# Attention steps of a fused attention and two routed feed-forward layers: the first two block rows of a pair in one step, other work behind the probabilities, q and k loaded a pair earlier

## Chip, cores and metric

One NeuronCore of a Trainium2 chip. The metric is the device time of one execution in microseconds (us), from first to last instruction and what lies around them. Of the engines, PE is TensorE, ACT is ScalarE, DVE is VectorE, POOL is GpSimd, and SP issues most of the DMA transfers.

## What is computed

Attention over B x H = 4 x 8 heads with S = 576 rows and D = 64 columns, mixed with a memory read-out, and then two routed feed-forward layers on the 2304 x 512 result. The change is in the attention alone.

```python
scores = scale * np.matmul(q, k.transpose(0, 1, 3, 2))
scores = np.where(causal, -1000000000.0, scores)
scores = scores - scores.max(-1, keepdims=True)
a = np.exp(scores)
a /= a.sum(-1, keepdims=True) + 1e-09
local = np.matmul(a, v)
...
mem_ret = np.einsum('bhsd,bhde->bhse', q_p, M_prev)
mem_norm = np.einsum('bhsd,bhd->bhs', q_p, z_prev)[..., None] + 1e-06
mem_out = mem_ret / mem_norm
...
return (g * mem_out + (1 - g) * local).astype(np.float32)
```

`q_p` is phi(q) = max(q, 0) + min(exp(q), 1). All of it is in float32. The routed layers choose one of eight experts for each row and add or store its two-matrix product.

## The kernel before

The five engines run programs of their own, written out by hand, which meet only at semaphores. The attention goes over 16 pairs of heads (p = 0 to 15). A head's 576 rows are NT = 5 block rows of 128 (the last one of 64, and both heads of the pair share one tile there). One step s handles one block row i of one pair, so a pair has five steps, and `divmod(s, NT)` gives pair and block row. Since the attention is causal, block row i needs i + 1 blocks of columns.

PE's order in a step s is: the scores of step s, with the causal mask added by a matmul (`scores`, `scores_last`; results in one of two halves of the PSUM tensor pS); work that some steps carry in addition; the transposes of the probabilities of step s - 2 (`turn_probs`); the product with v for step s - 3 (`values`, into out_ps). The additional work of a pair is the turn of q and k of the next pair (`turn`: eight transposes and two small ones), the memory product of the pair before (`memory`), and the output turn of the pair before (`turn_out`, which transposes oT, the values as kept in SBUF).

Turns, memory product, probabilities and output turn share three PSUM banks, the ring. `ring_jobs` lists all jobs in PE's order; job m takes bank m mod 3, and must wait until what job m - 3 wrote there has been copied out (`wait_bank`). Who copies: ACT the probabilities (`keep_probs`, into pT, semaphore pkept) and q (`keep_q`, q_kept); DVE k and the small turn (`keep_turned`, turned_kept), the memory product (`keep_memory`, mem_kept) and the output turn (`keep_local`, loc_kept).

The other steps that matter: DVE takes the maximum of a step's scores (maxed), ACT the exponentials with their sums (exped), each exponential an ACTIVATE with a small read of its accumulator. DVE's `keep_out` copies out_ps into oT (out_kept), once for the four full block rows and once for the last one (`last`); `scale_local` makes the factors for the local part by a chain of four small instructions, in which each waits for the one before; `make_phi` and POOL's rphi make phi(q). POOL adds the two parts (`added`).

SP's queue is in program order too: a wait in it holds all that is behind. In each pair it asks for q and k of pair p + 2 once pair p has been turned, for the memory operands (mem_done), for v (valued), and issues stores of x_mid and parts of the first experts' weights. q, k and v have two buffers each.

Of the kernel before, what the change touches and what calls it, by code (L numbers as in the profile page):

```python
# [5 lines left out]
def attention_and_two_routed_ffns(  # L6
# [21 lines left out]
    ALU = mybir.AluOpType  # L28
# [44 lines left out]
    with ctx:  # L73
# [246 lines left out]
        STEPS = NP * NT  # L320

        def prob_jobs(i):

            if i < 2:
                return [(None, 0, i + 1)]
            if i < NT - 1:
                return [(0, 0, i + 1), (1, 0, i + 1)]
            return [(None, 0, NT - 1), (None, NT - 1, NT)]

        JOBS_BEFORE = [0]  # L330
        for i in range(NT):
            JOBS_BEFORE.append(JOBS_BEFORE[-1] + len(prob_jobs(i)))
        PJ = JOBS_BEFORE[NT]
        EXPS = 2 * (NT - 1) + 1

        def prob_job(p, i, j):
            return p * PJ + JOBS_BEFORE[i] + j

        def exps_to(p, i, h):

            return p * EXPS + (2 * i + h + 1 if i < NT - 1 else EXPS)

        def turns_at(s):
            return s // NT + 1 if s % NT == 2 and s // NT + 1 < NP else None

        def mem_at(s):
            if s == STEPS:
                return NP - 1
            return s // NT - 1 if s % NT == 3 and 0 < s // NT < NP else None

        def out_at(s):
            if s == STEPS + 3:
                return NP - 1
            return s // NT - 1 if s % NT == 4 and 0 < s // NT < NP else None

        ring_jobs = [("turn", 0, part) for part in range(3)]
        for s in range(STEPS + 4):
            if turns_at(s) is not None:
                ring_jobs += [("turn", turns_at(s), part) for part in range(3)]
# [4 lines left out]
            if 2 <= s < STEPS + 2:  # L364
                p, i = divmod(s - 2, NT)
                ring_jobs += [("prob", p, (i, j)) for j in range(len(prob_jobs(i)))]
# [46 lines left out]
        def _(sp):  # L413
# [15 lines left out]

            load_v(0)  # L430
            load_qk(1)
# [10 lines left out]
            load_mz(0)  # L442

# [183 lines left out]
        def _(act):  # L627
# [17 lines left out]
            def keep_probs(p, i):  # L645
                for j, (hd, first, end) in enumerate(prob_jobs(i)):

                    act.wait_ge(pturned, prob_job(p, i, j) + 1)
                    width = (end - first) * P * (2 if hd is None and i < NT - 1 else 1)
                    at = (hd or 0) * (i + 1) * P + first * P  # L650
                    r = P if first < NT - 1 else ST
                    nc.scalar.copy(pT[0:r, (p * NT + i) % 2, at:at + width],  # L652
                                   bank("prob", p, (i, j))[0:r, 0:width]).then_inc(pkept, 1)
# [10 lines left out]
            for s in range(STEPS + 2):  # L664
                if turns_at(s) is not None:
# [8 lines left out]
                act.wait_ge(maxed, s + 1)  # L674
                if i < NT - 1:
                    for h in range(2):
                        at = prob_at[i] + h * KW[i]
                        nc.scalar.activation(probs[:, at:at + KW[i]], score_ps[s % 2][:, h, 0:KW[i]], ACT.Exp,  # L678
# [698 lines left out]
```

## Time and profile before

| | |
|---|---|
| median of 3 runs (lowest to highest) | 843.03 us (841.33 to 844.32) |
| the profiled execution: its own time | 844.47 us |
| the profiled execution: span, first to last instruction | 842.7 us |
| PE busy in the span | 727.1 us, 86% |
| PE weight loads | 504.1 us, 60% |
| DVE, ACT, POOL busy | 262.4, 261.1, 139.0 us |
| chain that ended last | PE 77%, DMA 7%, DVE 6% |
| attention | PE's first turn at 7.36, last output turn at 256.79 |
| mean granted clock of PE | 0.927 |

Times in the trace are microseconds from the span's start. A PE instruction's end is modelled, and matmuls are pipelined, so differences between starts tell more than busy times. A float32 matmul of the scores, values or memory product is two instructions (x4 stands for two of them), a transpose is one. The trace of a pair repeats with little change through the attention.

### The profile page before, as it was taken

What the parts mean: (1) busy time and instruction counts of PE and PEld (TensorE: products, weight loads), DVE (VectorE), ACT (ScalarE), POOL (GpSimd) and SP (SyncE); (2) the same over time, 40 slices, a digit from 0 to 9 for tenths busy, and PEclk for the clock granted to TensorE, in tenths of its full rate; (3) what the DMA queues carried; (4) which work ended last, traced back from release to release, by engine and by line L of the source; (5) the groups of instructions that cost most, each with busy time, mean ns of one, the idle gap of its engine ahead of it and who ended that gap; (6) DMA issues with size and microseconds to landing.
All of it is one profiled execution on the core that took longest, in us unless ns stands there. A gap on an engine that the chain in (4) does not pass through costs nothing.

```text
span 842.7 us, 13965 instructions
## 1 busy us (share of the span) xinstructions
PE 727.1 (86%) x5110; PEld 504.1 (60%) x5111; DVE 262.4 (31%) x684; ACT 261.1 (31%) x711; POOL 139.0 (16%) x144
## 2 busy tenths in 40 slices
PE   6999999999998927687876048999999999999994
PEld 3666666666663324454554046867777776868672
DVE  3677576776762370212112250100000000001010
ACT  4656556666564501222222201111111111111110
POOL 3122122211210020212122000111111111111110
PEclk9999999999998967988889557999999999999998
DMA  5245556466416000587824321111018751000100
GB/s 117 46 107 163 136 147 187 100 179 160 110 58 228 1 4 3 204 324 293 331 85 182 113 115 38 37 37 37 25 54 329 289 194 37 30 32 32 37 25 12
DMA packets 103434, 97.77 MB, mean 116 GB/s; under 512 B 71576, under 2 KB 76248, under 8 KB 103392
## 3 DMA queue, kind: packets, MB, share of 16 engines
q1 hardware_dynamic: 96640, 86.62, 32.2%
q0 software_dynamic: 5344, 10.55, 4.0%
q8 instruction: 26, 0.43, 0.2%
q10 hardware_dynamic: 1408, 0.04, 0.1%
q14 instruction: 16, 0.13, 0.0%
HBM read 89.78 MB, written 11.90 MB: 121 GB/s over the span
## 4 chain that ended last, share of the span: by engine, by line
PE 77%; DMA 7%; DVE 6%; SPq 4%; issue 4%; ACT 1%; POOLq 0%; POOL 0%; DVEq 0%
PE out_ps L1295 17%; PE pS L1282 14%; PE out_ps L1143 6%; PE out_ps L1326 5%; PE pS L1087 5%; PE ring L1282 5%; DMA probs<-x_mid,next_ids 4%; PE ring L1117 4%; PE pS L1225 2%; PE ring L1253 2%; DMA w<-in_k_dram 2%; PE ring L1069 2%; PE pS L1103 2%; PE ring L1154 2%; PE pS L1248 2%
## 5 line engine op out<-in xcount | busy, mean ns | idle before, releaser
L1295 PE MATMUL out_ps<-w,probs 128*128 128x512 f32 x352 | 154.7, 592 | 0.0
L1282 PEld LDWEIGHTS pS<-probs,w 128*128 128x128 f32 x1056 | 123.8, 195 | 11.5 <-issue 10.1
L1282 PE MATMUL pS<-probs,w 128*128 128x128 f32 x1056 | 124.0, 278 | 1.0 <-ACT probs L710 1.0
L1295 PEld LDWEIGHTS out_ps<-w,probs 128*128 128x128 f32 x352 | 65.2, 190 | 73.7 <-issue 73.7
L746 ACT ACTIVATE probs<-pS 128x256 f32<-128x256 f32 x66 | 25.3, 383 | 236.1 <-PE pS L1282 236.1
L652 ACT COPY pT<-ring 128x512 f32<-128x512 f32 (+3 forms) x128 | 59.7, 493 | 69.0 <-PE ring L1117 56.7
L1045 DVE TENSOR_SCALAR pT<-out_ps,this_gate 128x512 f32<-128x512 f32 x22 | 16.5, 750 | 191.1 <-PE out_ps L1295 191.1
L572 POOL DMA_INDIRECT probs<-x_mid,next_ids x34 | 34.1, 1002 | 223.3 <-PE ring L1253 131.5
L678 ACT ACTIVATE probs<-pS,nmax 128x128 f32<-128x128 f32 (+3 forms) x128 | 66.4, 528 | 2.3 <-DVE nmax L863 2.3
L863 DVE TENSOR_REDUCE nmax<-pS 128x2 f32<-128x256 f32 (+1 forms) x64 | 52.6, 821 | 41.0 <-PE pS L1091 41.0
L1143 PE MATMUL out_ps<-pT,w 128*64 128x128 f32 (+2 forms) x960 | 64.2, 265 | 0.8 <-DVE w L853 0.8
L1143 PEld LDWEIGHTS out_ps<-pT,w 128*64 128x64 f32 (+1 forms) x960 | 45.5, 136 | 15.8 <-issue 11.4
L1087 PE MATMUL pS<-w 64*128 64x128 f32 (+3 forms) x256 | 53.4, 495 | 0.7 <-DVE w L780 0.7
L1253 PE MATMUL ring<-ident,probs 128*128 128x128 f32 x136 | 23.1, 296 | 35.3 <-DMA probs<-x_mid,next_ids 26.5
L1117 PE MATMUL ring<-ident,probs 128*128 128x128 f32 x320 | 49.4, 276 | 1.9 <-DVE t_both L834 1.0
L577 POOL DMA_INDIRECT out_dram<-pT,this_ids x22 | 22.4, 1017 | 148.3 <-issue 121.6
L555 POOL TENSOR_SCALAR rphi<-w 128x576 f32<-128x576 f32 x16 | 26.3, 1645 | 118.7 <-DVE w L780 118.7
L710 ACT COPY probs<-ring 128x512 f32<-128x512 f32 (+1 forms) x34 | 17.5, 516 | 83.8 <-PE ring L1253 82.6
L1326 PE MATMUL out_ps<-w,probs 128*64 128x512 f32 x160 | 41.4, 664 | 2.0 <-ACT probs L736 1.2
L1282 PE MATMUL ring<-probs,w 128*128 128x128 f32 x352 | 42.9, 275 | 0.0
L1306 PE MATMUL pS<-w,probs 128*64 128x256 f32 x320 | 40.4, 404 | 1.3 <-ACT probs L710 1.3
L1282 PEld LDWEIGHTS ring<-probs,w 128*128 128x128 f32 x352 | 41.1, 192 | 0.0
(193 smaller groups left out, 833.1 us busy)
## 6 DMA issues: line engine op xcount, KB each, us to landing
w<-in_moe_w_dram SPq DMA_DIRECT2D x128, 512.0 KB, 6.8
w<-in_q_dram SPq DMA_DIRECT2D x32, 128.0 KB, 4.8
w<-in_k_dram SPq DMA_DIRECT2D x32, 128.0 KB, 4.0
w<-in_v_dram SPq DMA_DIRECT2D x32, 128.0 KB, 2.4
x_mid<-x SPq DMA_DIRECT2D x8, 512.0 KB, 3.3
probs<-x_mid,next_ids POOLq DMA_INDIRECT x34, 3.3
w<-in_q_dram SPq DMA_DIRECT2D x16, 32.0 KB, 4.6
w<-in_k_dram SPq DMA_DIRECT2D x16, 32.0 KB, 4.1
```

Of the source, the lines that this page charges most:

```text
L572: pool.indirect_dma_start(out=xrow[0:UNIT[l], :], out_offset=None, in_=x_mid[:, :], in_offset=bass.IndirectOffsetOnAxis(ap=which, axis=0), ...
L652: nc.scalar.copy(pT[0:r, (p * NT + i) % 2, at:at + width], bank("prob", p, (i, j))[0:r, 0:width]).then_inc(pkept, 1)
L678: nc.scalar.activation(probs[:, at:at + KW[i]], score_ps[s % 2][:, h, 0:KW[i]], ACT.Exp, bias=nmax[:, p % 2, i, h:h + 1], accum_out=den[:, ...
L863: nc.vector.tensor_reduce(nmax[:, p % 2, i, :], score_ps[s % 2][:, :, 0:KW[i]], X, ALU.max, negate=True).then_inc(maxed, 1)
L1087: nc.tensor.matmul(dst[:, h, 0:KW[i]], qT[p % 2][d, i * P:(i + 1) * P], kT[p % 2][d, 0:KW[i]], start=True, stop=False)
L1117: last = nc.tensor.transpose(dst[:, n * P:(n + 1) * P], probs[:, at:at + P], ident[:, :])
L1143: last = nc.tensor.matmul(dst, raw[p % 2][2][0:k, kb, d], src[0:k, at:at + n], start=kb == 0, stop=kb == i)
L1253: last = nc.tensor.transpose(xt_ps[:, c * U:(c + 1) * U], xrow[:, c * P:(c + 1) * P], ident[0:U, 0:U])
L1282: last = nc.tensor.matmul(h_ps[f // 2][:, f % 2 * U:(f % 2 + 1) * U], w1_sb[n][:, c, f * P:(f + 1) * P], xT[:, c, :], start=c == 0, stop=c ...
L1295: last = nc.tensor.matmul(y_ps[:, :], hT[:, f, :], w2_sb[n][:, f, :], start=f == 0, stop=f == FC - 1)
L1306: last = nc.tensor.matmul(h0_ps[g][a * M:(a + 1) * M, :], xT[:, c, 0:M], w1_sb[n][:, c, a * HF + g * HQ:a * HF + (g + 1) * HQ], start=c == ...
L1326: last = nc.tensor.matmul(y_ps[a * M:(a + 1) * M, :], hT0[:, f, a * M:(a + 1) * M], w2_sb[n][:, a * (FC // 2) + f, :], start=f == 0, stop= ...
```

## The change

A pair now has four steps, NS = NT - 1. Step t = 0 handles block rows 0 and 1 together (`ROWS`): their scores stand side by side in the same half of pS, one matmul for each head adds both masks, two maxima and four exponentials follow, the six blocks of transposed probabilities go to two banks of three, one for each head, and in `values` the block of v that both rows use meets both in one matmul of 256 columns. Turn, memory product and output turn come behind `turn_probs` in a step, and ACT's and DVE's orders follow suit: ACT's exponentials come ahead of `keep_q` and `exp_q`, DVE does `keep_memory` ahead of `scale_local` and the last rows' `keep_out`. SP asks for q and k of pair p + 3 after the turn of pair p + 1, and v for pair p + 1 where it asked for p + 2 (the same event, the values of pair p - 1).

```diff
-        STEPS = NP * NT
+        NS = NT - 1
+        STEPS = NP * NS
+        ROWS = [(0, 1)] + [(i,) for i in range(2, NT)]
...
+            if t < NS - 1:
+                blocks = [(i, kb) for i in ROWS[t] for kb in range(i + 1)]
+                return [(h, blocks) for h in range(2)]
+            return [(None, [(NT - 1, kb) for kb in range(NT - 1)]), (None, [(NT - 1, NT - 1)])]
...
         def turns_at(s):
-            return s // NT + 1 if s % NT == 2 and s // NT + 1 < NP else None
+            return s // NS + 1 if s % NS == 1 and s // NS + 1 < NP else None
...
-            return s // NT - 1 if s % NT == 3 and 0 < s // NT < NP else None
+            return s // NS - 1 if s % NS == 2 and 0 < s // NS < NP else None
...
-            return s // NT - 1 if s % NT == 4 and 0 < s // NT < NP else None
+            return s // NS - 1 if s % NS == 3 and 0 < s // NS < NP else None
...
         for s in range(STEPS + 4):
+            if 2 <= s < STEPS + 2:
+                p, t = divmod(s - 2, NS)
+                ring_jobs += [("prob", p, (t, j)) for j in range(2)]
             if turns_at(s) is not None:
...
             load_qk(0)
 
+            load_qk(1)
             load_v(0)
-            load_qk(1)
             load_v(1)
...
             load_mz(0)
+            sp.wait_ge(turned, 3)
+            load_qk(2)
...
-                if p + 2 < NP:
-                    sp.wait_ge(turned, 3 * p + 3)
-                    load_qk(p + 2)
+                if p + 3 < NP:
+                    sp.wait_ge(turned, 3 * (p + 1) + 3)
+                    load_qk(p + 3)
...
-                if p + 2 < NP:
-                    sp.wait_ge(valued, 2 * p + 2)
-                    load_v(p + 2)
+                if 1 <= p and p + 1 < NP:
+                    sp.wait_ge(valued, 2 * p)
+                    load_v(p + 1)
...
+                act.wait_ge(maxed, s + 1)
+                if t < NS - 1:
+                    for h in range(2):
+                        for n, i in enumerate(ROWS[t]):
+                            at = prob_at[i] + h * KW[i]
+                            src = score_ps[s % 2][:, h, n * P:n * P + KW[i]]
...
                 if turns_at(s) is not None:
                     keep_q(turns_at(s))
-                if s >= 2:
-                    keep_probs(*divmod(s - 2, NT))
-                p, i = divmod(s, NT)
-                if p == NP:
-                    continue
-                if i == 3 and p + 1 < NP:
+                if t == 2 and p + 1 < NP:
                     exp_q(p + 1)
...
                 if turns_at(s) is not None:
                     keep_turned(turns_at(s))
-                if i == 2 and p:
+                if t == 1 and p:
+                    keep_out(p - 1, False)
+                if mem_at(s) is not None:
+                    keep_memory(mem_at(s))
+                if t == 2 and p:
                     scale_local(p - 1)
                     keep_out(p - 1, True)
-                if mem_at(s) is not None:
-                    keep_memory(mem_at(s))
-                if i == 4 and p + 1 < NP:
+                if out_at(s) is not None:
+                    keep_local(out_at(s))
+                if t == 3 and p + 1 < NP:
                     make_phi(p + 1)
...
+                for n, i in enumerate(ROWS[t]):
+                    for h in range(2):
+                        d = slice(h * D, (h + 1) * D)
+                        nc.tensor.matmul(dst[:, h, n * P:n * P + KW[i]], qT[p % 2][d, i * P:(i + 1) * P], kT[p % 2][d, 0:KW[i]],
+                                         start=n == 0, stop=False)
...
+                        if t == 0:
+                            at, n = h * 3 * P + 2 * P * kb, 2 * P if kb == 0 else P
+                            dst = out_ps[d, kb * P:2 * P]
...
+                if back:
+                    turn_probs(*back, 0)
+                if p < NP and t == NS - 1:
+                    scores_last(s, 1)
+                if back:
+                    turn_probs(*back, 1)
                 if turns_at(s) is not None:
                     turn(turns_at(s))
                 if mem_at(s) is not None:
                     memory(mem_at(s))
                 if out_at(s) is not None:
                     turn_out(out_at(s))
-                if back:
-                    for j in range(len(prob_jobs(back[1]))):
-                        turn_probs(*back, j)
-                        if j == 0 and p < NP and i == NT - 1:
-                            scores_last(s, 1)
```

What this does to the order is shown at three places. A number behind a name is that of the ring's bank, and in brackets are the semaphores that the instruction waits for.

First, PE at the turn of the next pair. Before, the turn (L1069, and the small one L1072) follows the scores, and the transposed probabilities of the first block row (L1117) come behind it:

```order
L1087 MATMUL pS<-w 128x384
L1091 MATMUL pS<-causal,identb 128x128 x2
L1069 MATMUL ring2<-ident,w 128x128 [waits pkept,qk_loaded1]
L1069 MATMUL ring2<-ident,w 128x128 x3
L1069 MATMUL ring0<-ident,w 128x128 [waits pkept]
L1069 MATMUL ring0<-ident,w 128x128 x3
L1072 MATMUL ring1<-ident,w 128x64 [waits pkept]
L1072 MATMUL ring1<-ident,w 128x64
L1117 MATMUL ring2<-ident,probs 128x128 [waits q_kept,exped]
L1117 MATMUL ring2<-ident,probs 128x128
L1143 MATMUL out_ps<-pT,w 64x64 [waits pkept,out_kept]
```

Now, with the last block row's probabilities (L1128) ahead of the turn (L1075, L1078) and the third row's values (L1155) behind it:

```order
L1102 MATMUL pS<-causal,identb 128x128 x2
L1128 MATMUL ring0<-ident,probs 128x128 [waits loc_kept,exped]
L1128 MATMUL ring0<-ident,probs 128x128 x3
L1128 MATMUL ring1<-ident,probs 64x128 [waits pkept,exped]
L1075 MATMUL ring2<-ident,w 128x128 [waits pkept,qk_loaded1]
L1075 MATMUL ring2<-ident,w 128x128 x3
L1075 MATMUL ring0<-ident,w 128x128 [waits pkept]
L1075 MATMUL ring0<-ident,w 128x128 x3
L1078 MATMUL ring1<-ident,w 128x64 [waits pkept]
L1078 MATMUL ring1<-ident,w 128x64
L1155 MATMUL out_ps<-pT,w 64x128 [waits pkept]
```

The turn's second part now takes ring0, which the last block row's probabilities filled five transposes earlier; before, its banks had been filled in earlier steps.

Second, PE from the last row's second half of scores on. Now the output turn (L1176) stands behind these transposes, and behind it the merged values and the merged scores (L1094, L1098):

```order
L1114 MATMUL pS<-w 64x288 x2
L1117 MATMUL pS<-causal_last,identb 128x64
L1128 MATMUL ring1<-ident,probs 128x128 [waits mem_kept,exped]
L1128 MATMUL ring1<-ident,probs 128x128 x2
L1176 MATMUL ring2<-ident,w 128x128 [waits mem_kept,out_kept]
L1176 MATMUL ring2<-ident,w 128x128 x3
L1176 MATMUL ring0<-ident,w 128x128 [waits pkept]
L1155 MATMUL out_ps<-pT,w 64x256 [waits pkept,out_kept,v_loaded1]
L1155 MATMUL out_ps<-pT,w 64x256
L1155 MATMUL out_ps<-pT,w 64x128 x2
L1094 MATMUL pS<-w 128x128 [waits turned_kept,q_kept,exped]
L1094 MATMUL pS<-w 128x128
```

Before, the output turn (L1164) stood ahead of both, right behind the first half:

```order
L1143 MATMUL out_ps<-pT,w 64x128 [waits pkept,out_kept,v_loaded1]
L1143 MATMUL out_ps<-pT,w 64x128
L1103 MATMUL pS<-w 64x288 [waits exped]
L1103 MATMUL pS<-w 64x288
L1164 MATMUL ring0<-ident,w 128x128 [waits mem_kept,out_kept]
L1164 MATMUL ring0<-ident,w 128x128 x3
L1164 MATMUL ring1<-ident,w 128x128 [waits mem_kept]
L1117 MATMUL ring2<-ident,probs 128x128 [waits pkept,exped]
L1117 MATMUL ring2<-ident,probs 128x128 x2
L1103 MATMUL pS<-w 64x288 x2
```

It moved by one half of scores and two blocks of transposes relative to the scores, while the wait for out_kept, which it had, now is for a copy made later.

Third, DVE in the step of the memory product. Before, the factors of the local part (c_loc) and the last rows' copy (L853) came ahead of the maximum (L863) and the memory's part (c_mem):

```order
L815 COPY den<-den 64x1 [waits exped]
L816 TENSOR_SCALAR c_loc<-den 128x10 [waits mix_chain]
L817 RECIPROCAL c_loc<-c_loc 128x10 [waits mix_chain]
L818 TENSOR_TENSOR c_loc<-c_loc,gtab 128x10 [waits mix_chain]
L853 COPY w<-out_ps 128x64 [waits valued,mix_chain]
L863 TENSOR_REDUCE nmax<-pS 128x2 [waits scored]
L826 TENSOR_SCALAR c_mem<-ring0 128x6 [waits mem_done]
L826 TENSOR_SCALAR c_mem<-ring1 128x4 [waits mem_done]
L828 RECIPROCAL c_mem<-c_mem 128x10 [waits mix_chain]
L829 TENSOR_TENSOR c_mem<-c_mem,gtab 128x10 [waits mix_chain]
L834 TENSOR_TENSOR t_both<-ring0,c_mem 128x384 [waits added,mix_chain]
L834 TENSOR_TENSOR t_both<-ring1,c_mem 128x256
```

Now they come behind it:

```order
L830 TENSOR_SCALAR c_mem<-ring1 128x6 [waits mem_done]
L830 TENSOR_SCALAR c_mem<-ring2 128x4 [waits mem_done]
L832 RECIPROCAL c_mem<-c_mem 128x10 [waits mix_chain]
L833 TENSOR_TENSOR c_mem<-c_mem,gtab 128x10 [waits mix_chain]
L838 TENSOR_TENSOR t_both<-ring1,c_mem 128x384 [waits added,mix_chain]
L838 TENSOR_TENSOR t_both<-ring2,c_mem 128x256
L819 COPY den<-den 64x1 [waits exped]
L820 TENSOR_SCALAR c_loc<-den 128x10 [waits mix_chain]
L821 RECIPROCAL c_loc<-c_loc 128x10 [waits mix_chain]
L822 TENSOR_TENSOR c_loc<-c_loc,gtab 128x10 [waits mix_chain]
L857 COPY w<-out_ps 128x64 [waits valued,mix_chain]
L870 TENSOR_REDUCE nmax<-pS 128x1 [waits scored]
```

The copy that PE's output turn waits for (L857) is now the last link of one chain that begins with the memory product.

## Rows read from the trace of the kernel before

**Rows 1.** The page's first line.

```profile
span 842.7 us, 13965 instructions
```

**Rows 2.** Timeline of PE over one pair: start us, us, engine, line, operation.

```profile
135.81 0.33 PE L1072 MATMUL ring<-ident,w 64*128 64x64 f32 x2
136.21 0.41 PE L1117 MATMUL ring<-ident,probs 128*128 128x128 f32 x2
136.56 0.95 PE L1143 MATMUL out_ps<-pT,w 128*64 128x64 f32 x20
137.43 1.13 PE L1087 MATMUL pS<-w 64*128 64x512 f32 x4
...
139.79 0.60 PE L1117 MATMUL ring<-ident,probs 128*128 128x128 f32 x4
140.32 0.44 PE L1143 MATMUL out_ps<-pT,w 128*64 128x128 f32 x4
140.69 0.70 PE L1103 MATMUL pS<-w 64*64 64x288 f32 x4
...
142.37 0.70 PE L1103 MATMUL pS<-w 64*64 64x288 f32 x4
...
143.50 0.66 PE L1143 MATMUL out_ps<-pT,w 128*64 128x128 f32 x8
144.09 0.49 PE L1087 MATMUL pS<-w 64*128 64x128 f32 x4
...
144.63 1.04 PE L1117 MATMUL ring<-ident,probs 128*128 128x128 f32 x8
...
146.41 0.70 PE L1087 MATMUL pS<-w 64*128 64x256 f32 x4
...
147.17 0.72 PE L1122 MATMUL ring<-ident,probs 128*128 128x128 f32 x5
...
149.81 1.04 PE L1069 MATMUL ring<-ident,w 128*128 128x128 f32 x8
```

**Rows 3.** Windows, turn to turn: us, PE, PEld, DVE, ACT, POOL busy, clock, DMA.

```profile
134.84:149.81 14.97, 14.90 (x145) 10.11 (x144) 10.50 (x23) 9.66 (x28) 3.23 (x2) 1.00 0.64 171
...
72.92:89.60 16.68, 15.07 (x145) 10.11 (x143) 11.45 (x24) 9.66 (x28) 3.22 (x2) 1.00 0.60 155
```

**Rows 4.** Waits, 20 to 300 us: total, times, longest us.

```profile
PEld ring L1069 <- DMA w<-in_k_dram: 2.6, 3, 1.7
```

**Rows 5.** Timeline of SP's issues, 72 to 90 us.

```profile
84.47 1.39 SPq L418 DMA_DIRECT2D w<-in_k_dram  x1
```

**Rows 6.** Timeline of ACT in the same pair as rows 2.

```profile
135.48 0.58 ACT L658 COPY w<-ring 128x512 f32<-128x512 f32 x1 [0.99 <-PE ring L1069]
...
145.28 1.07 ACT L652 COPY pT<-ring 128x512 f32<-128x512 f32 x2 [0.41 <-PE ring L1117]
```

**Rows 7.** The page's groups of instructions: busy us, mean ns, idle before.

```profile
L1143 PEld LDWEIGHTS out_ps<-pT,w 128*64 128x64 f32 (+1 forms) x960 | 45.5, 136 | 15.8 <-issue 11.4
...
L1117 PE MATMUL ring<-ident,probs 128*128 128x128 f32 x320 | 49.4, 276 | 1.9 <-DVE t_both L834 1.0
```

**Rows 8.** Windows for line 678 on ACT alone: us, busy, clock, DMA.

```profile
146.20:147.10 0.90, 0.82 (x4) 1.00 1.33 260
148.40:149.50 1.10, 1.02 (x4) 1.00 0.15 29
```

**Rows 9.** Timeline of DVE in the same pair.

```profile
136.91 0.15 DVE L815 COPY den<-den 64x1 f32<-64x1 f32 x1
...
138.21 0.23 DVE L853 COPY w<-out_ps 128x64 f32<-128x64 f32 x1
...
139.96 0.22 DVE L826 TENSOR_SCALAR c_mem<-ring 128x6 f32<-128x6 f32 x2
...
140.67 0.89 DVE L834 TENSOR_TENSOR t_both<-ring,c_mem 128x384 f32<-128x384 f32 x2
```

**Rows 10.** Timeline of the first pair's turn.

```profile
7.36 1.94 PE L1069 MATMUL ring<-ident,w 128*128 128x128 f32 x8 [7.36 <-DMA w<-in_k_dram]
```

More of the change, by code:

```diff
@@ L643, in exp_q, with keep_probs @@
                 nc.scalar.activation(phi[p % 2][:, 0:S], qT[p % 2], ACT.Exp).then_inc(phi_exp, 1)
[L645 to L653, printed above, removed]
+            def keep_probs(p, t):
+                for j, (hd, blocks) in enumerate(prob_jobs(t)):
+                    act.wait_ge(pturned, prob_job(p, t, j) + 1)
+                    width = len(blocks) * P
+                    at = (hd or 0) * width if hd is not None else j * (NT - 1) * P
+                    r = ST if (hd, j) == (None, 1) else P
+                    nc.scalar.copy(pT[0:r, (p * NS + t) % 2, at:at + width],
+                                   bank("prob", p, (t, j))[0:r, 0:width]).then_inc(pkept, 1)
             def keep_q(p):
@@ L1107, in scores_last, with turn_probs, values @@
                                      start=False, stop=True).then_inc(scored, 1)
-            def turn_probs(p, i, j):
-                hd, first, end = prob_jobs(i)[j]
-                pe.wait_ge(exped, exps_to(p, i, 1 if hd is None else hd))
-                wait_bank("prob", p, (i, j))
-                dst = bank("prob", p, (i, j))
-                if i < NT - 1:
-                    for n, (h, kb) in enumerate((h, kb) for h in ((0, 1) if hd is None else (hd,)) for kb in range(first, end)):
-                        at = prob_at[i] + h * KW[i] + kb * P
-                        last = nc.tensor.transpose(dst[:, n * P:(n + 1) * P], probs[:, at:at + P], ident[:, :])
-                else:
-                    for n, kb in enumerate(range(first, end)):
-                        r = P if kb < NT - 1 else ST
-                        at = prob_at[i] + kb * P
-                        last = nc.tensor.transpose(dst[0:r, n * P:(n + 1) * P], probs[:, at:at + r], ident[:, :])
+            def turn_probs(p, t, j):
+                hd, blocks = prob_jobs(t)[j]
+                pe.wait_ge(exped, exps_to(p, t, 1 if hd is None else hd))
+                wait_bank("prob", p, (t, j))
+                dst = bank("prob", p, (t, j))
+                for n, (i, kb) in enumerate(blocks):
+                    r = ST if kb == NT - 1 else P
+                    at = prob_at[i] + (hd or 0) * KW[i] + kb * P
+                    last = nc.tensor.transpose(dst[0:r, n * P:(n + 1) * P], probs[:, at:at + r], ident[:, :])
                 last.then_inc(pturned, 1)
-            def values(p, i):
-                if i == 0:
+            def values(p, t):
+                if t == 0:
                     pe.wait_ge(v_loaded[p % 2], (p // 2 + 1) * 16 * 3)
@@ L1170, in _ @@
             for s in range(STEPS + 4):
-                p, i = divmod(s, NT)
-                back = divmod(s - 2, NT) if 2 <= s < STEPS + 2 else None
-                if p < NP and i < NT - 1:
+                p, t = divmod(s, NS)
+                back = divmod(s - 2, NS) if 2 <= s < STEPS + 2 else None
+                if p < NP and t < NS - 1:
                     scores(s)
```

104 lines of the change are left out of this document (49 added, 55 removed).

## The prediction

> **What bounds the kernel now.** I read the page first, for the span [rows 1], then TensorE's timeline over one pair of heads in the attention's steady part [rows 2], then the windows from one pair's first turn to the next [rows 3]. The reader is to see two things. A pair takes 14.97 us, and PE is busy for 14.90 of them [rows 3]. "Busy" hides waits, since a matmul's record is longer than its pitch, so I work from start to start: a transpose's record is 276 ns long [rows 7], but eight of them take 1.04 us (149.81) [rows 2], a pitch of 0.11. By these pitches PE streams nearly without a hole, and ScalarE (9.66 us) and VectorE (10.50 us) have slack on average [rows 3]. So in steady pairs PE's order of work is the bound, and a wait on another engine costs only if it ends after PE gets there. The one larger loss is in the windows: the pair from 72.92 takes 16.68 us [rows 3], and the table of waits shows PE's weight loads waiting 3 times, 2.6 us in all, for k of a coming pair [rows 4]. In that pair SP issues k's last part at 84.47 [rows 5], and the turn begins only at 89.60, where the window ends.
>
> **The change, PE's work.** One pair, all from [rows 2] unless said.
> 1. Values. First row 140.32 to 140.69, 0.37; second 143.50 to 144.09, 0.59; together 0.96. Merged there are as many instructions as in the second alone, four of them twice as wide; the two heads run side by side, so that adds two pitches of 0.11: 0.80. Saved 0.16.
> 2. Scores. 144.09 to 144.63 is 0.54, 146.41 to 147.17 is 0.76: 1.30. Merged: the same columns, two masks of double width instead of four. I take 1.28. Saved 0.02; bounds 0 and 0.06 (half of four masks).
> 3. Seams. Four transposes and the step to values take 0.53 (139.79 to 140.32), that is 4 x 0.11 and 0.09 for the change of shape. Before, five transposing blocks run into values; after, only the turn, the memory product, the output turn and one block of probabilities do, and the turn's change back to probabilities is gone. Two seams fewer: 0.19 saved. Bounds 0.09 and 0.28, since the trace has no memory product that runs into values.
> Work saved: 0.37 a pair.
> 4. The old wait. The small turn at 135.81 would be followed at 135.81 + 0.22 + 0.09 = 136.12; the first row's transposes start at 136.21, because their bank waits for ScalarE's copy of q: 135.48 + 0.58 = 136.06, and 0.15 later PE starts [rows 6]. With the slower first pitch after a wait (0.03) that is 0.12 a pair. After the change this copy is two steps old when its bank is wanted, so it goes.
>
> A rule of the Trainium skill would price point 1 higher. The row first: eight value instructions take 0.59, though eight of their weight loads at a mean of 136 ns are 1.09 [rows 7], so loads run under the streaming. "TensorE: Matmul & The Clock Gate" (Part 3, what overlaps and what doesn't) says that a weight load overlaps running matmuls only when its row group differs; these have the same rows. By that rule the four loads that vanish would give another 0.54 a pair, 8 to 9 us in all. The row contradicts it.
>
> **The waits that come.** Both are bank waits, and both follow from the new order.
> 5. The turn now stands right behind the last row's two banks of transposed probabilities. Its first bank is free, its second is the one just filled. Let those transposes begin at T. The fourth starts at T + 0.33 and is out 0.27 later; ScalarE starts 0.04 behind it (144.63 + 0.33 + 0.27, and the copy at 145.28 [rows 6]); the copy of 512 columns takes 0.58; PE follows in 0.15: T + 1.37. Unhindered, five transposes and the first four of the turn end at T + 0.99. Stall 0.38, and 0.03 for the first pitch: 0.41 a pair. It needs ScalarE free at T + 0.64. Ahead of it stand four exponentials in a row: two records of the first block row fill 0.82 and of the second 1.02 us [rows 8]; less two overlaps of 0.1, 1.63 in all. They start when the copies of the step before end. With those transposes beginning at U, the copies end at U + 0.64 + 2 x 0.48 = U + 1.6 (two take 1.07 with 0.1 of overlap and tail [rows 6]), the exponentials at U + 3.24. T is U + 1.78 (144.63 to 146.41, eight transposes and values of the third row) + 0.98 (its scores: 0.76 and 0.22 for 128 columns more) = U + 2.76, so the copy is wanted at U + 3.40. ScalarE is free 0.16 before. Cover, but thin.
> 6. The output turn now follows the memory product by one step, and VectorE's work between them is a chain: reduction of the memory's norms (139.96 to 140.67, of which 0.07 can be done earlier: 0.64), two products into t_mem (0.89, next start 0.08 before its end: 0.81), then scale_local, which before was done ahead of the memory (136.91 to 138.21: 1.30), and the copy of the last rows into oT (0.23) [rows 9]. With 0.04 before and 0.15 behind: 3.17 us after the memory product is out. PE's way from there: values of the last row (136.56 to 137.43, 0.87), the half of the last row's scores with three transposes (142.37 to 143.50 is 1.13 with the mask; 1.09 without it), the other half with mask and three transposes (1.13 less a seam of 0.09), and it starts 0.07 before the product is out. Sum 2.93. Stall 0.24. Bounds: 0 if the chain is 0.24 shorter; 0.33 if the memory product's seam is free.
> Queued behind PE in both waits are the values of the step and the next scores; VectorE and ScalarE have nothing then that is late. The order of values, keep_out and the next maximum costs nothing: the maximum of the last row is taken some 0.2 late, and its exponential is wanted a step later.
> Net per pair: -0.37 - 0.12 + 0.41 + 0.24 = +0.16. Some 14 pairs carry the waits: +2.2. The first and the last pair have no such turn or output turn and keep their 0.37 each: -0.7. Together +1.5.
>
> **The loads.** q and k for a pair are now asked for two turns ahead, some 30 us instead of 15 less the wait for values, v, store and weight parts; the copy buffer is free at that point since it was just turned. SP issues as many transfers a pair as before. The queue is moved past the waits for turned, memory and values; v is asked for at the same event as before, now behind q, k and the memory operands, and is wanted more than 10 us later. So the 2.6 us [rows 4] go: -2.6; bounds 0 and -2.6. The weight parts go out a pair earlier, which nothing waits for.
>
> Sum: +1.5 - 2.6 = -1.1 against the span of 842.7 [rows 1], 841.6. The profiled time of that execution, 844.47, is 1.4 over the median of the runs, 843.03; the forecast for the median is 843.0 - 1.1 = **841.9 us**. What follows the attention is untouched and shifts with it.
>
> **Rivals.**
> - B, the new waits do not bite. If both vanish, a pair takes 0.49 less: 16 x 0.49 = 7.8, and 2.6: 832.6. If only one does: 14 x 0.41 or 14 x 0.24 off the forecast, 836.2 or 838.5. For it speaks the slack on ScalarE and VectorE; against it, that both are chains of latencies which [rows 6, 9] give in full.
> - C, slower: ScalarE's four exponentials run past the point where the last row's copy is wanted. The cover is 0.16; beyond it each 0.1 us late adds 0.1 to the turn's wait in 14 pairs. 0.5 late beyond the cover is +7.0: 848.9. It decides from 0.26 late beyond the cover (over 845.6). Against it: the maxima are small and the copies of [rows 6] have their data in time.
> - D, the change in the loads does nothing, since transfers of weights or stores still delay them: +1.5 alone, 844.5.
> - E, the clock. "TensorE: Matmul & The Clock Gate" (a second failure mode, cycling through PSUM banks) says that small idles between groups can let the clock drop. The mechanism here would be the 0.4 us wait in front of the turn in each pair. Eight turning transposes take 1.94 at the lower level in the first pair [rows 10] and 1.04 at the upper [rows 2]; that block alone, 14 times, is +12.6: 854. The windows give a granted clock of 1.00 over the pair that held a wait of 1.5 us [rows 3], so hardly.
>
> **Chances.** Forecast A 0.50, with a range of its own from 840 to 844 (seams and the wait on VectorE at their bounds). B 0.20, C 0.13, D 0.12, E 0.02, something else 0.03. For 8 in 10 the range reaches through B with one wait and through part of C: 836.5 to 846.5. About 0.3%, 2.5 us, is what a measurement of this kernel can tell from no change. Faster than 840.5: B and a quarter of A, 0.33. Slower than 845.6: most of C, E, half of the rest, and a part of D where run and estimate scatter: 0.18. Same: 0.49.
>
> **What would show it.** In the profile after: a pair of about 15.1 us from turn to turn, alike in all pairs, with none for k; PE starting the turn's second bank 0.38 late behind the 512-column copy; the output turn 0.24 late behind the oT copy. Step 1 is right if merged values take 0.80, step 2 if merged scores take 1.28. A pair near 14.5 us makes me wrong by B; a copy that starts right behind an exponential, instead of 0.04 behind the transposes, by C; a load waiting on k by D.

## The result and the profile after

| | before | changed |
|---|---|---|
| median of 6 runs (lowest to highest) | 843.67 us (841.33 to 845.33) | 829.62 us (828.76 to 829.86) |
| profiled execution: span | 842.7 us | 827.9 us |
| first turn to last output turn | 7.36 to 256.79 | 7.39 to 242.71 |
| a steady pair, turn to turn | 14.97 us | 14.36 us |
| mean granted clock of PE | 0.927 | 0.926 |

The ratio is 0.9833, with a 95% interval from 0.9816 to 0.985: 14.1 us faster. The forecast of 841.9 us and its range from 836.5 to 846.5 both missed; the case is nearer to rival B, though only one of its two waits stayed away. What follows the attention takes as long as before: 842.7 - 256.79 = 585.9 us, now 827.9 - 242.71 = 585.2.

PE's timeline over a pair of the changed kernel, in the columns of [rows 2]:

```profile
139.98 0.72 PE L1128 MATMUL ring<-ident,probs 128*128 128x128 f32 x5
140.53 1.39 PE L1075 MATMUL ring<-ident,w 128*128 128x128 f32 x8
141.85 0.34 PE L1078 MATMUL ring<-ident,w 64*128 64x64 f32 x2
142.11 1.09 PE L1155 MATMUL out_ps<-pT,w 128*64 128x128 f32 x16
...
146.20 0.89 PE L1155 MATMUL out_ps<-pT,w 128*64 128x64 f32 x18
146.83 0.45 PE L1114 MATMUL pS<-w 64*64 64x288 f32 x1
146.92 0.23 PE L1155 MATMUL out_ps<-pT,w 64*64 64x64 f32 x2
...
147.56 0.54 PE L1128 MATMUL ring<-ident,probs 128*128 128x128 f32 x3
...
148.71 0.53 PE L1128 MATMUL ring<-ident,probs 128*128 128x128 f32 x3
149.07 0.71 PE L1176 MATMUL ring<-ident,w 128*128 128x128 f32 x5
149.71 0.87 PE L1155 MATMUL out_ps<-pT,w 128*64 128x256 f32 x8
150.51 0.93 PE L1094 MATMUL pS<-w 64*128 64x128 f32 x8
151.37 0.39 PE L1098 MATMUL pS<-causal,identb 128*128 128x256 bf16 x2
151.59 1.04 PE L1128 MATMUL ring<-ident,probs 128*128 128x128 f32 x8
```

Read starts, not lengths. The merged values take 149.71 to 150.51, 0.80; the merged scores 150.51 to 151.59, 1.08, of which the eight matmuls ahead of the masks are 0.86. The output turn starts 0.36 after three transposes (148.71 to 149.07), which is their own pace: it doesn't wait. The turn (140.53 to 141.85) takes 1.32 for eight transposes that took 0.97 before, also by starts (134.84 [rows 3] to 135.81 [rows 2]): here is the wait that was forecast, 0.35.

The window from that turn to the next, in the columns of [rows 3], and, from the table of waits from 10 to 250 us, the row of the turn:

```profile
140.53:154.89 14.36, 14.23 (x139) 9.88 (x138) 9.66 (x24) 9.65 (x29) 3.59 (x2) 1.00 0.56 150
```

```profile
PEld ring L1075 <- ACT pT L654: 5.1, 14, 0.4
```

That is the turn's wait, 14 times 0.36 as idle time of the weight loads. No row is left in which the turn waits for k, as it did in [rows 4]. ACT and DVE in the same pair, in the columns of [rows 6] and [rows 9]:

```profile
140.33 0.23 ACT L678 ACTIVATION_READ_ACCUMULATOR probs<-pS,nmax 128x1 f32 x1
140.62 0.74 ACT L654 COPY pT<-ring 128x512 f32<-128x512 f32 x2
```

```profile
147.88 0.15 DVE L819 COPY den<-den 64x1 f32<-64x1 f32 x1
148.06 0.17 DVE L820 TENSOR_SCALAR c_loc<-den 128x10 f32<-128x10 f32 x1
...
148.72 0.22 DVE L857 COPY w<-out_ps 128x64 f32<-128x64 f32 x1
```

ACT's copy starts at 140.62, which is T + 0.64 with T = 139.98, as forecast, and ACT is free at 140.56 (140.33 + 0.23): the cover, forecast as 0.16, was 0.06 and held. DVE's chain from L819 to the start of L857 takes 0.84, where it took 1.30 [rows 9]. The gain is in L820: 0.17 us.

The 14.1 us, from turn starts: 13 steady intervals give 13 x 0.61 = 7.9; what seven of these intervals had beyond 14.97 before (16.68 the largest, 15.64 the next) gives 2.8; the first two intervals, 20.66 us together and now 18.27, give 2.4; and from the last turn to the last output turn it takes 30.38 instead of 31.37, 1.0.

### The profile page after: what moved, and what is told of

The parts are those of the page before. It is cut to its first block, busy times and chain, and to the rows that moved or that the text cites. A ratio compares the mean times of both kernels' runs of the same rounds, so it can differ in the third digit from the quotient of the medians.

```text
span 827.9 us, 13773 instructions
## 1 busy us (share of the span) xinstructions
PE 714.4 (86%) x5014; PEld 500.8 (60%) x5015; DVE 250.4 (30%) x684; ACT 260.4 (31%) x711; POOL 144.2 (17%) x144
## 4 chain that ended last, share of the span: by engine, by line
PE 80%; DVE 6%; DMA 6%; issue 3%; ACT 2%; SPq 1%; POOLq 0%; POOL 0%; DVEq 0%
PE out_ps L1308 18%; PE pS L1295 15%; PE out_ps L1155 7%; PE ring L1128 6%; PE pS L1094 6%; PE out_ps L1339 5%; PE ring L1295 5%; DMA probs<-x_mid,next_ids 4%; PE pS L1238 2%; PE ring L1266 2%; PE pS L1114 2%; PE ring L1166 2%; PE pS L1261 2%; PE ring L1211 2%; PE ring L1075 2%
## 5 line engine op out<-in xcount | busy, mean ns | idle before, releaser
L654 ACT COPY pT<-ring 128x384 f32<-128x384 f32 (+2 forms) x128 | 58.0, 493 | 71.5 <-PE ring L1128 70.6
L1155 PE MATMUL out_ps<-pT,w 128*64 128x128 f32 (+3 forms) x896 | 60.6, 271 | 0.8 <-DVE w L857 0.8
L1128 PE MATMUL ring<-ident,probs 128*128 128x128 f32 (+1 forms) x400 | 58.7, 277 | 0.0
L1266 PE MATMUL ring<-ident,probs 128*128 128x128 f32 x136 | 23.6, 302 | 35.5 <-DMA probs<-x_mid,next_ids 27.0
L1155 PEld LDWEIGHTS out_ps<-pT,w 128*64 128x64 f32 (+1 forms) x896 | 43.5, 136 | 12.8 <-issue 5.4
L1094 PE MATMUL pS<-w 64*128 64x128 f32 (+3 forms) x256 | 49.1, 482 | 0.7 <-DVE w L784 0.7
L547 POOL TENSOR_TENSOR x<-t_both 128x640 f32<-128x640 f32 x16 | 30.4, 1899 | 102.4 <-DVE t_both L847 102.4
L1128 PEld LDWEIGHTS ring<-ident,probs 128*128 128x128 f32 (+1 forms) x400 | 42.7, 140 | 7.8 <-ACT probs L678 6.6
```

The costliest lines, as they stand in the source:

```text
L654: nc.scalar.copy(pT[0:r, (p * NS + t) % 2, at:at + width], bank("prob", p, (t, j))[0:r, 0:width]).then_inc(pkept, 1)
L1094: nc.tensor.matmul(dst[:, h, n * P:n * P + KW[i]], qT[p % 2][d, i * P:(i + 1) * P], kT[p % 2][d, 0:KW[i]], start=n == 0, stop=False)
L1128: last = nc.tensor.transpose(dst[0:r, n * P:(n + 1) * P], probs[:, at:at + r], ident[:, :])
L1155: last = nc.tensor.matmul(dst, raw[p % 2][2][0:k, kb, d], src[0:k, at:at + n], start=kb == 0, stop=kb == i)
L1266: last = nc.tensor.transpose(xt_ps[:, c * U:(c + 1) * U], xrow[:, c * P:(c + 1) * P], ident[0:U, 0:U])
```

## The experiments

Ratios are to the kernel before, on the same chip and in the same rounds; the changed kernel's is 0.9833. "Pair" is the steady time from turn to turn. The first four take the change apart, the next three undo one cause each by which I explain the missed sum, the last two use what was found.

### The loads alone (loads_alone)

The kernel before, with only SP's new order (the start of its queue and the loads of v follow it as in the change, and are left out here):

```diff
-                if p + 2 < NP:
-                    sp.wait_ge(turned, 3 * p + 3)
-                    load_qk(p + 2)
+                if p + 3 < NP:
+                    sp.wait_ge(turned, 3 * (p + 1) + 3)
+                    load_qk(p + 3)
```

> The kernel before with the change's order of loads alone. Theory S (PE's stream): the attention before loses 2.7 us to q and k that come late, and nothing else; so 2.7 us less than before, about 841, and every pair from the third on at 14.97 us from turn to turn. Rival L (loads): a good part of the 14 us comes from transfers that no longer collide; then 6 us less or more, and pairs shorter than 14.97.

842.84 us against 844.77, ratio 0.9978 [0.9965, 0.9991]: 1.9 us faster. Each steady pair takes 14.97, without the one of 16.68. The loads' term (-2.6) is confirmed in kind, and in size it lies within the interval.

### Four steps without the new loads (loads_undone)

The changed kernel with SP's old order, that is the diff above the other way round.

> The changed kernel with the loads as before. Theory S: the waits for k come back, and a pair 0.6 us shorter leaves less time for them: 3 to 8 us more than the changed kernel, 833 to 838, in few pairs. Rival N (the loads add nothing once the steps are merged): 829 to 831.

890.76 us against 844.77, ratio 1.0545 [1.0501, 1.0588]: some 60 us over the changed kernel, where I expected 3 to 8. PE waits for k in nearly every pair. Of its table of waits and timelines, SP's first and then PE's:

```profile
PEld ring L1073 <- DMA w<-in_k_dram: 41.6, 13, 4.5
```

```profile
163.87 0.92 SPq L416 DMA_DIRECT2D w<-in_v_dram  x2
...
172.23 1.18 SPq L418 DMA_DIRECT2D w<-in_k_dram  x1
```

```profile
154.84 1.97 PE L1073 MATMUL ring<-ident,w 128*128 128x128 f32 x8 [3.24 <-DMA w<-in_k_dram]
...
175.67 1.97 PE L1073 MATMUL ring<-ident,w 128*128 128x128 f32 x8 [3.93 <-DMA w<-in_k_dram]
```

q and k stand in SP's queue behind v, and v waits for the values of a pair (valued). With five steps these values stand close behind the turn in the same step (136.56 to 137.43, turn at 134.84) [rows 2, 3]; with four they come a step later (from 146.20, turn at 140.53, in the changed kernel). So here v is asked for 9 us after the turn (154.84 to 163.87), k's last part at 172.23, and the turn comes at 175.67, 20.83 after the one before, where 14.4 was to be had. The clock is also down behind these waits: the turns' eight transposes take 1.90 (154.84 to 156.74), about as in the first pair [rows 10], with a granted clock of 0.50 from 154.84 to 159.04, and the window over the pair grants 0.84 of the clock:

```profile
150.89:171.73 20.84, 17.60 (x144) 12.01 (x142) 10.16 (x24) 10.41 (x33) 3.57 (x2) 0.84 0.39 106
```

So the lower of its two levels (1.2 instead of 2.4 GHz) holds for some time behind idles of 3.24 and 3.93 us, while the wait of 0.36 in a pair of the changed kernel leaves it at 1.00. The Trainium skill, "TensorE: Matmul & The Clock Gate" (HAM oscillation), tells of such a kernel, whose clock falls while it waits for transfers between bursts; the trace agrees.

### The old order of the ring (order_undone)

The changed kernel, with turn, memory product and output turn ahead of the probabilities again, in the ring and in PE's and ACT's programs. DVE's order stays that of the changed kernel. PE's part of the edit:

```diff
+                if turns_at(s) is not None:
+                    turn(turns_at(s))
+                if mem_at(s) is not None:
+                    memory(mem_at(s))
+                if out_at(s) is not None:
+                    turn_out(out_at(s))
                 if back:
                     turn_probs(*back, 0)
...
-                if turns_at(s) is not None:
-                    turn(turns_at(s))
-                if mem_at(s) is not None:
-                    memory(mem_at(s))
-                if out_at(s) is not None:
-                    turn_out(out_at(s))
```

> The changed kernel with turn, memory product and output turn put back ahead of the probabilities (and ACT's copy of q ahead of its copies of probabilities); merged rows and early loads stay. Theory S: the output turn then meets a copy into oT that is not there, 1.2 to 1.5 us a pair, so 845 to 850. Rival O (the order is of no account, the merge brings it all): within 3 us of the changed kernel, 829 to 833.

879.12 us, ratio 1.0413 [1.0384, 1.0442], pair 17.37. The direction is as expected, the size is not, and the mechanism is another one than the oT copy. PE's timeline of it:

```profile
144.12 0.52 PE L1128 MATMUL ring<-ident,probs 128*128 128x128 f32 x3 [1.54 <-DVE t_both L847]
...
156.28 0.52 PE L1128 MATMUL ring<-ident,probs 128*128 128x128 f32 x3 [1.09 <-DVE t_both L838]
```

With four steps and this order the last probabilities of a step want a bank that the memory product or the output turn has just filled, and DVE's products out of it (L838, L847) come after its maxima and its chain: 1.54 and 1.09 us of wait in each pair. For the 1.54 the reason is in part this run's own mixture of orders. DVE sits idle until the last row's maximum, which it takes ahead of the product:

```profile
142.62 0.76 DVE L870 TENSOR_REDUCE nmax<-pS 128x1 f32<-128x576 f32 x1 [1.97 <-PE pS L1117]
```

The output turn, begun at 140.72, is through before the scores of 141.74, but its product (L847) begins only at 143.29. In the kernel before, DVE's program has this product ahead of that maximum. So the run shows that the merge doesn't go with the old order of PE and ACT beside the new one of DVE; how it would do with the old order in all engines, no run shows.

### The new order in five steps (merge_undone)

The kernel before, with the new loads and the new order of ring, PE, ACT and DVE, but no merged rows.

> The changed kernel's order and loads, but five steps a pair as before. Theory S: a pair gives back 0.16 (values), 0.2 (scores), 0.1 (a seam) and 0.24 (the last row's values no longer end beside the last row's scores), 0.7 in all: a pair near 15.06, about 840. Rival O2 (the order brings most of it): a pair below 14.7, under 835.

834.89 us, ratio 0.9886 [0.9864, 0.9907], pair 14.64, where my steps gave 15.06. The rival of the expectation came, a pair below 14.7. Against the 14.97 of loads_alone the order alone saves 0.33 a pair, and brings no new wait in the steady pairs. The 0.33 are step 4's wait for ACT's q copy (0.12), an old wait of the output turn for the memory's bank (0.055), one of the two seams (0.09), since the small turn runs straight into values, and there 0.26 instead of the 0.31 that I allowed (0.05). 0.02 is left over. PE's timeline shows the turn running through, 0.97 for eight transposes, since with five steps only the first row's two transposes stand ahead of it, in one bank:

```profile
145.38 0.39 PE L1119 MATMUL ring<-ident,probs 128*128 128x128 f32 x2
145.61 1.04 PE L1071 MATMUL ring<-ident,w 128*128 128x128 f32 x8
146.58 0.33 PE L1074 MATMUL ring<-ident,w 64*128 64x64 f32 x2
146.84 0.95 PE L1145 MATMUL out_ps<-pT,w 128*64 128x64 f32 x20
```

The merge on top of it gives the other 0.28: values 0.16, scores 0.22, a seam 0.09, the last row's values beside its scores, which are shown below, 0.15, less the turn's wait of 0.35 (0.27 by these).

### The masks of the merged rows apart (masks_apart)

In the changed kernel, each of the two rows' scores is followed by its own masks, so four matmuls of scores no longer run on to the next four:

```diff
+                    for h in range(2):
+                        last = nc.tensor.matmul(dst[:, h, (n + i) * P:(n + i + 1) * P], identb[:, :], causal[:, :],
+                                                start=False, stop=i == ROWS[t][-1])
...
```

> The changed kernel, but each of the two merged block rows is followed by its own two mask matmuls, so that the four score matmuls no longer stand in one run. Theory U (an unbroken run of score matmuls pays the 0.1 us seam only at its first and last change): scores of the merged step take 1.30 us again instead of 1.09, 0.21 a pair, so 3.3 us more than the changed kernel. Rival: the 0.2 us come from the wider masks, and then at most 0.1 a pair, 1.5 us.

836.36 us, ratio 0.9887 [0.9867, 0.9908], pair 14.68, 0.32 more. PE's timeline:

```profile
154.70 0.49 PE L1094 MATMUL pS<-w 64*128 64x128 f32 x4
155.13 0.28 PE L1097 MATMUL pS<-causal,identb 128*128 128x128 bf16 x2
155.34 0.70 PE L1094 MATMUL pS<-w 64*128 64x256 f32 x4
155.98 0.29 PE L1097 MATMUL pS<-causal,identb 128*128 128x128 bf16 x2
156.10 1.04 PE L1124 MATMUL ring<-ident,probs 128*128 128x128 f32 x8
```

The scores take 1.40 (154.70 to 156.10) where merged ones take 1.08. The eight matmuls take 0.43 and 0.64, 1.07 in two runs, and 0.86 in one. Two masks ahead of scores take 0.21 (155.13 to 155.34), and 0.12 ahead of transposes (155.98 to 156.10), which use all of PE as the masks do (128*128, where a head's scores have 64*128). So each change of shape costs about 0.1, and the merge removes them inside its scores: what my step 2 left out. The run costs 0.11 more than the 0.21 expected, since a mask stands ahead of scores in it, as in none of the other versions. The rival, that the wider masks save the time, is out: two of them take 0.22 (151.37 to 151.59), and two narrow ones take 0.12 where transposes follow, so four would take 0.24.

### The last row's values, short block first (short_block_first)

```diff
-                for kb in range(i + 1):
+                order = [NT - 1] + list(range(NT - 1)) if t == NS - 1 else list(range(i + 1))
+                for kb in order:
...
```

> The changed kernel, but the last row's values take their block of 64 rows first, not last. Theory V: in the changed kernel the 64-row block at the end runs beside the first 64-row scores of the last block row, so that from values to the transposes it takes 1.36 us and not 1.53; with a block of 128 rows at the end this goes, 0.15 to 0.2 a pair, 2.4 to 3.2 us more than the changed kernel. Rival: the overlap is one of records only, and the time stays within 0.5 us.

834.68 us, ratio 0.9874 [0.9854, 0.9894], pair 14.51, 0.15 more. PE's timeline:

```profile
148.73 0.95 PE L1156 MATMUL out_ps<-pT,w 64*64 64x64 f32 x20
149.61 0.70 PE L1114 MATMUL pS<-w 64*64 64x288 f32 x4
150.24 0.55 PE L1128 MATMUL ring<-ident,probs 128*128 128x128 f32 x3
```

Values and half of the scores take 1.51 instead of 1.36 (146.20 to 147.56). In the changed kernel the last values (L1155) and the first scores of the last row (L1114) have both the shape 64*64, and by their starts run side by side: the scores start at 146.83, ahead of two value matmuls at 146.92. Before, these two groups weren't neighbours. What the 0.15 consists of, the run leaves open: in it the scores follow values of the shape 128*64, so there is also one change of shape more, which by masks_apart costs about 0.1. The pair accounts for 2.0 us; the ratios differ by 0.0041 (3.5 us), of which their intervals leave the rest open.

### POOL back beside DVE's small chain (pool_beside_scale)

Only POOL's rphi is held until the memory product was kept:

```diff
+                    if p > 1:
+                        pool.wait_ge(mem_kept, 2 * (p - 1))
```

> The changed kernel, but POOL's maximum for phi waits until the memory product is kept, and so runs beside DVE's factors for the local part. Theory G (DVE's addition in SBUF waits for POOL, 0.62 instead of 0.17 us): the addition takes 0.62 again, the copy into oT comes 0.45 later, the output turn waits 0.4 to 0.45 in each pair, 5.5 to 6.5 us more than the changed kernel. Rival A (it was ACT's accumulator reads into the same tile that held it up): 0.17 as before this edit, no change in time.

838.83 us, ratio 0.9918 [0.9898, 0.9938], pair 14.84, 0.48 more. Its timelines of POOL, DVE and PE:

```profile
152.76 1.65 POOL L559 TENSOR_SCALAR rphi<-w 128x576 f32<-128x576 f32 x1 [9.70 <-DVE t_both L840]
```

```profile
152.79 0.66 DVE L822 TENSOR_SCALAR c_loc<-den 128x10 f32<-128x10 f32 x1
```

```profile
153.44 0.53 PE L1130 MATMUL ring<-ident,probs 128*128 128x128 f32 x3
154.22 0.77 PE L1178 MATMUL ring<-ident,w 128*128 128x128 f32 x5 [0.26 <-DVE w L859]
154.92 0.44 PE L1157 MATMUL out_ps<-pT,w 128*64 128x256 f32 x2
```

DVE's operation of ten columns takes 0.66 as soon as POOL's runs beside it, PE's output turn starts 0.78 after the transposes instead of 0.36, and takes 0.06 longer by itself: the 0.48. The expectation's rival, ACT's reads into the same tile, is out. This is the wait of step 6, 0.42 where 0.24 was forecast: PE's way to it is 0.13 shorter (2.87 by starts from the last row's values to the output turn, 146.20 to 149.07 in the changed kernel, for which step 6 has 0.87 + 1.09 + 1.04), and DVE's operation 0.04 longer. It was absent in the changed kernel because POOL's rphi had moved away:

```profile
143.06 1.65 POOL L557 TENSOR_SCALAR rphi<-w 128x576 f32<-128x576 f32 x1 [4.72 <-ACT w L660]
```

It follows ACT's copy of q, and ends at 144.71, where scale_local now begins at 147.88. Before, it ran from 137.03, beside DVE's operation of 0.62 us at 137.09:

```profile
137.03 1.65 POOL L555 TENSOR_SCALAR rphi<-w 128x576 f32<-128x576 f32 x1 [7.35 <-DVE w L780]
```

```profile
137.09 0.62 DVE L816 TENSOR_SCALAR c_loc<-den 128x10 f32<-128x10 f32 x1
```

### The values ahead of the turn (values_before_turn)

```diff
-                if turns_at(s) is not None:
-                    turn(turns_at(s))
...
                     values(*divmod(s - 3, NS))
+                if turns_at(s) is not None:
+                    turn(turns_at(s))
```

> The changed kernel with the third row's values ahead of the turn instead of behind it. Theory S: the wait of 0.29 us for the bank in the middle of the turn and its slow first transposes (0.06) lie under the values then, and the change of shapes costs nothing more or 0.09: 0.26 to 0.35 a pair less, 3.5 to 5 us faster than the changed kernel, about 825.5. Rival: q and k of the next pair come 1.0 us later, and the wait moves to the next step's transposes, whose bank ACT's copy of q must free: no change.

826.29 us, ratio 0.9763 [0.9742, 0.9784], pair 14.01, 0.35 less. PE's timeline:

```profile
138.75 1.09 PE L1155 MATMUL out_ps<-pT,w 128*64 128x128 f32 x16
139.77 1.09 PE L1075 MATMUL ring<-ident,w 128*128 128x128 f32 x8
140.79 0.27 PE L1078 MATMUL ring<-ident,w 64*128 64x64 f32 x1
```

The third row's values, 1.02 of work that needs no bank of the ring, now cover ACT's copy, and the turn takes 1.02 instead of 1.32. The wait of step 5 was real, and one exchange in PE's program removes it. Of the 0.35, 0.30 are in the turn. The rest is the balance of two others: probabilities run into values, 0.10 more (138.10 to 138.75 for the five, now 0.65 instead of 0.55), and the small turn is followed by scores of its own shape, 64*128, which begin at 140.81, 0.02 after it.

### Both halves of the last scores together (halves_together)

On top of the last one: the second half of the last row's scores ahead of its first transposes, and scale_local a step earlier in DVE's order.

```diff
-                if back:
-                    turn_probs(*back, 0)
                 if p < NP and t == NS - 1:
                     scores_last(s, 1)
                 if back:
+                    turn_probs(*back, 0)
                     turn_probs(*back, 1)
```

> The kernel with values ahead of the turn, and in addition both halves of the last row's scores in one run ahead of the probabilities, with DVE's factors for the local part moved a step earlier so that the copy into oT is not late. Theory S: two seams fewer and one run of scores, 0.2 to 0.3 a pair, 3 to 5 us less than with values ahead of the turn alone, near 822.5. Rival: the first half of the probabilities now comes 0.6 us later, ACT's copies with it, and a bank wait eats it: no change.

822.62 us against 845.02, ratio 0.9743 [0.9713, 0.9772], pair 13.74, another 0.27 less, of which two changes of shape fewer make about 0.2. It is the fastest version, by the ratios some 7.6 us ahead of the changed kernel. PE's timeline, in which the six transposes are one run:

```profile
142.10 1.13 PE L1115 MATMUL pS<-w 64*64 64x288 f32 x7
143.17 0.20 PE L1118 MATMUL pS<-causal_last,identb 128*128 128x64 bf16 x1
143.21 0.86 PE L1129 MATMUL ring<-ident,probs 128*128 128x128 f32 x6
```

## Why the prediction was wrong

The view of what bounds the kernel held: PE's order of work, start to start. The sum of a pair missed by 0.77: +0.16 forecast, -0.61 measured.

- **Step 1, merged values 0.80:** measured 0.80 (149.71 to 150.51). The weight loads that vanish gave nothing beyond that. By the rule of the Trainium skill, "TensorE: Matmul & The Clock Gate" (Part 3, what overlaps and what doesn't), they would have given another 0.54; these rows don't bear it out.
- **Step 2, merged scores 1.28:** mis-sized. It was 1.08, -0.22 instead of -0.02 against 1.30. I counted columns and masks, and had bounds of 0 and 0.06 from these alone, though I priced changes of shape in step 3. masks_apart shows the term.
- **Step 3, seams -0.19:** in agreement with merge_undone, in which one of them is gone, and with its distance to the changed kernel, which has the other. No run measures one alone.
- **Step 4, ACT's q copy -0.12:** gone, as said. Behind the small turn PE runs on into values (141.85 to 142.11), and merge_undone has the same.
- **Step 5, +0.41:** the mechanism held, with the copy at T + 0.64. Its price was 0.35 (1.32 against 0.97). values_before_turn takes the wait away, and its turn is 0.30 shorter.
- **Step 6, +0.24: this step failed.** No wait came. I took the chain's 1.30 (136.91 to 138.21) [rows 9] as a property of its instructions. But 0.45 of it was POOL's rphi, which ran beside the 0.62 us operation, and the change that moved the chain left rphi elsewhere: the chain took 0.84, and the step's own bound of 0 asked for one 0.24 shorter. pool_beside_scale puts the two together again and gets the wait.
- **Left out:** the last row's values beside its scores, -0.15 (1.36 against the 0.88 + 0.63 that the two take apart in merge_undone); short_block_first shows the same 0.15 for the neighbourhood of the two 64*64 groups. The small turn up to the values takes 0.26 (141.85 to 142.11), 0.05 under what I allowed, and the memory bank's old wait, 0.055, had no term.
- **Ends, -0.7:** -3.4 measured. Of the 2.4 in the first intervals, 1.0 is only that a group of values stands behind the turn now, and is done after the last turn instead. The tail is 1.0 shorter all the same: 1.0 us of PE's wait for DVE's t_both (its row stands in [rows 7]) is gone there. The rest no run separates.
- **Loads, -2.6:** -2.8 in the trace, -1.9 by loads_alone. But I priced it as an independent term, and rival D's 844.5 as the case without it. With four steps that case is 890.76: SP's wait for valued then ends a step behind the turn, too late for the next k. I had looked at what the new queue order is late for, and not at what the old one would be.

By difference: 13 pairs x 0.77 is 10.0, the ends 2.7, the rest 0.3: 13.0 us, from a forecast change of -1.1 to the measured -14.1. Rival B was right about the output turn's wait alone, for which it gave 838.5, but not by the slack that it named: the wait stayed away because POOL did. The terms of work that I had left out took the time beyond. Rival C didn't come, as ACT was free 0.06 before its copy. For rival E, the clock is 1.00 over a pair with its wait of 0.36. (That the first pair ran at the lower level was read from its 1.94 alone; loads_undone has 1.90 at a granted clock of 0.50.) The rule that the prediction names there from the Trainium skill, "TensorE: Matmul & The Clock Gate" (a second failure mode), isn't borne out by this pair; the drop in loads_undone is behind long waits for transfers.

## What to carry to other kernels

Before a chain's time is carried to its new place, ask of each duration in it who ran beside it there: an operation of ten columns that takes 0.62 us, where its neighbours of the same size take 0.17 and 0.22, is a sign of contention. Price a PE timeline by its changes of tile shape as well as by its columns, both within a merged group and at its edges. When a loop gets shorter, walk through each wait in the DMA queue again, for an order that had slack in five steps may have none in four.

## What the runs showed of the hardware

- DVE and POOL hinder one another in some operations, and in these rows it is the later one to start that pays. POOL from 137.03, DVE's ten columns (L816) from 137.09: 0.62. With POOL idle: 0.17. Not every operation pays: the next two of the chain (L817, L818) begin at 137.75 and 138.00, while POOL's record runs to 138.68, and take 0.22 and 0.17, as with POOL idle (L821, L822). After, DVE's make_phi starts at 150.51 and takes 0.75, and POOL's addition, at 150.74, takes 1.95:

```profile
150.51 0.75 DVE L791 SCALAR_TENSOR_TENSOR w<-w,rphi 128x576 f32<-128x576 f32 x1
```

```profile
150.74 1.95 POOL L547 TENSOR_TENSOR x<-t_both 128x640 f32<-128x640 f32 x1 [6.04 <-DVE t_both L847]
```

  Before, POOL's addition was first (143.08, 1.59) and make_phi second (143.92, 1.36):

```profile
143.08 1.59 POOL L545 TENSOR_TENSOR x<-t_both 128x640 f32<-128x640 f32 x1 [4.41 <-DVE t_both L843]
```

```profile
143.92 1.36 DVE L787 SCALAR_TENSOR_TENSOR w<-w,rphi 128x576 f32<-128x576 f32 x1
```

  The Trainium skill, "GPSIMD Engine Reference" (section 1, Specifications), says that the two share their SBUF interfaces, and contend where DVE has two inputs in SBUF or runs in a 2-port mode. The trace agrees for make_phi, which has two such inputs. L818 has two as well and doesn't pay in these rows, and whether L816 ran in such a mode no row shows.
- A change between matmuls of different shapes in PE (64*128, 128*64, 128*128) costs about 0.1 us at the upper level of the clock, nearly a transpose's pitch of 0.11: two masks took 0.21 ahead of scores and 0.12 ahead of transposes, eight scores 1.07 in two runs and 0.86 in one. Neighbours of one partial shape can run beside each other: values and scores of 64*64 started at 146.83 and 146.92.
